# Weighted values of a two-layer attention block: split fp32r products against whole fp32 products in column halves

### Which function is being tuned?

```python
for e in range(E):                       # B, S, D = 8, 576, 512;  E, Hd = 4, 64
    q, k, v = x @ wq[e], x @ wk[e], x @ wv[e]
    scores = scale * (q @ k.transpose(0, 2, 1))
    scores = np.where(causal, -1000000000.0, scores)
    a = softmax(scores)
    ye = a @ v @ wo[e]                   # a @ v is what the change computes in another way
    out += (weight of expert e for this token, 0 if not chosen) * ye
```

### What was edited?

- V and the transposed weights stay whole fp32 (one copy by ScalarE); their low parts (a VectorE subtraction for each unit and each tile of V) are gone.
- For each tile of keys there is one fp32 product for each expert: 64 columns of weights, the pair's two experts in the lower and upper half of one PSUM tile, one after the other in the program. Before there were two fp32r products (pt_hi, pt_lo) with 128 columns for each expert, in two PSUM tiles.
- The sum of two halves (ScalarE copy otmp, VectorE add into ofull) is gone. The split of the outputs reads PSUM: ScalarE writes the high part and VectorE the low one, range by range; GpSimd's split is gone. OT is there twice.
- Both experts of a pair are weighed at one step of the program.

```diff
-        V = [sb(f"v{n}", [P, NT, E, P], F32R, st2) for n in range(2)]
+        V = [sb(f"v{n}", [P, NT, E, HD], F32, st2) for n in range(2)]
-        PT = [[sb(f"pt{h}_{x}", [P, 2, TILES_OF[SUBS[h][1] - 1], CHUNK[h]], F32R, st2) for x in ("hi", "lo")] for h in range(2)]
+        PT = [sb(f"pt{h}", [P, 2, TILES_OF[SUBS[h][1] - 1], CHUNK[h]], F32, st2) for h in range(2)]
...
-        WEIGH = {7: [(0, 0, 0), (0, 0, 1)], 12: [(0, 1, 0)], 13: [(0, 1, 1)], 16: [(1, 0, 0), (1, 0, 1)], UNITS + 3: [(1, 1, 0)], UNITS + 4: [(1, 1, 1)]}
+        WEIGH = {7: [(0, 0)], 12: [(0, 1)], 16: [(1, 0)], UNITS + 3: [(1, 1)]}
...
-            def split_out(st, shift, g, cols=slice(0, S), nth=None):
-                need2(pool, "othi_a", st, shift, (nth or g) + 1)
-                pool.tensor_tensor(OT[1][:, g, cols], OF[:, g, cols], plain(OT[0][:, g, cols]), ALU.subtract).then_inc(sems["otlo_g"], 1)
...
-            def low_half(st, shift, w, turn):
-                p, h, e = w
+            def sums_hi(st, shift, w, first, turn):
+                p, h = w
                 need2(act, "o_mm", st, shift, order_of(w, turn) + 1)
-                act.copy(otmp[:, e, 0 : CHUNK[h]], OB[e][HD:P, 0 : CHUNK[h]]).then_inc(sems["otmp_a"], 1)
+                if (st[1] + shift) >= 2:
+
+                    need2(act, "out_mm", st, shift - 2, NT)
+                act.copy(OT[(st[1] + shift) % 2][0][:, p, COLS[h]], OB[order_of(w, turn) % 2][:, 0 : CHUNK[h]]).then_inc(sems["othi_a"], 1)
...
-                        act.copy(kept(u, 0, turn), kept_from(u, turn)).then_inc(sems["pthi_a"], 1)
+                        act.copy(kept(u, turn), kept_from(u, turn)).then_inc(sems["pt_a"], 1)
...
-                    dve.tensor_tensor(to[:, x, :, HD:P], src[:, 0 : E * HD].rearrange("p (e c) -> p e c", e=E), plain(to[:, x, :, 0:HD]), ALU.subtract).then_inc(sems["vlo_v"], 1)
...
-            def add_halves(st, shift, w, first, turn):
-                p, h, e = w
-                need2(dve, "otmp_a", st, shift, order_of(w, turn) + 1)
...
-                dve.tensor_tensor(OF[e * HD : (e + 1) * HD, p, o : o + CHUNK[h]], OB[e][0:HD, 0 : CHUNK[h]], otmp[:, e, 0 : CHUNK[h]], ALU.add).then_inc(sems["osum_v"], 1)
+            def sums_lo(st, shift, w, turn):
+                p, h = w
+                need2(dve, "othi_a", st, shift, order_of(w, turn) + 1)
+                hi, lo = [x[:, p, COLS[h]] for x in OT[(st[1] + shift) % 2]]
+                dve.tensor_tensor(lo, OB[order_of(w, turn) % 2][:, 0 : CHUNK[h]], plain(hi), ALU.subtract).then_inc(sems["otlo_v"], 1)
...
-                        dve.tensor_tensor(kept(u, 1, turn), kept_from(u, turn), plain(kept(u, 0, turn)), ALU.subtract).then_inc(sems["ptlo_v"], 1)
...
-                    need2(pe, "ptlo_v", st, shift, u - far + 1)
+                    need2(pe, "pt_a", st, shift, u - far + 1)
...
-                v = V[(st[1] + shift) % 2]
-                terms = []
-                for j in range(TILES_OF[s1 - 1]):
+                v, tiles = V[(st[1] + shift) % 2], TILES_OF[s1 - 1]
+                for j in range(tiles):
                     at = (max(s0, 2 * j) - s0) * HQ
-                    terms += [(v[:, j, 2 * p + e, :], PT[h][x][:, e, j, at : CHUNK[h]], at) for x in range(2)]
-                for n, (l, r, at) in enumerate(terms):
-                    ins = pe.matmul(OB[e][:, at : CHUNK[h]], l, r, start=(n == 0), stop=(n == len(terms) - 1))
+                    for e in range(2):
+                        ins = pe.matmul(OB[nth % 2][e * HD : (e + 1) * HD, at : CHUNK[h]], v[:, j, 2 * p + e, :], PT[h][:, e, j, at : CHUNK[h]],
+                                        start=(j == 0), stop=(j == tiles - 1), skip_group_check=True)
                 ins.then_inc(sems["o_mm"], 1)
```

More of the change, by code:

```diff
@@ L127, in program @@
             wvg_in = sb("wvg_in", [P, KT, E * HD + E], F32, st)
-        OT = [sb(f"ot_{x}", [P, EP, SP], F32R, st2) for x in ("hi", "lo")]
+        OT = [[sb(f"ot0_{x}", [P, EP, SP], F32R, st2) for x in ("hi", "lo")]]
         sb("rest_of_raw", [P, 4 * KT * P + KT * (E * HD + E) - 2 * EP * SP], F32, st2)
@@ L150, in program @@
         rrec = sb("rrec", [P, 2, UNITS], F32, st2)
-        V = [sb(f"v{n}", [P, NT, E, P], F32R, st2) for n in range(2)]
+        V = [sb(f"v{n}", [P, NT, E, HD], F32, st2) for n in range(2)]
         PR = [sb(f"prob{s}", [P, P * TILES_OF[s]], F32, st2) for s in range(NS)]
-        PT = [[sb(f"pt{h}_{x}", [P, 2, TILES_OF[SUBS[h][1] - 1], CHUNK[h]], F32R, st2) for x in ("hi", "lo")] for h in range(2)]
-        OF = sb("ofull", [P, EP, S], F32, st2)
-        otmp = sb("otmp", [HD, 2, CHUNK[1]], F32, st2)
+        PT = [sb(f"pt{h}", [P, 2, TILES_OF[SUBS[h][1] - 1], CHUNK[h]], F32, st2) for h in range(2)]
+        OT.append([sb(f"ot1_{x}", [P, EP, SP], F32R, st2) for x in ("hi", "lo")])
         with ExitStack() as st:
@@ L232, in program @@
         for name, per in (
[L233 to L236, removed]
+            ("qk_mm", 8), ("v_mm", NT), ("s_mm", UNITS), ("p_t", UNITS), ("o_mm", 4), ("out_mm", NT),
+            ("qkhi_a", 8), ("v_a", NT), ("exp_a", UNITS), ("pt_a", UNITS), ("othi_a", 4), ("osb_a", NT), ("gexp_a", 1),
+            ("qklo_v", 8), ("lg_v", NT), ("gate_v", 13), ("nmax_v", UNITS), ("rrec_v", UNITS), ("otlo_v", 4),
+            ("yhi_g", KT), ("ylo_g", KT), ("pscale_g", UNITS),
         ):
@@ L256, in program @@
             FILL[9 + n] = ("OUT", n)
-        WEIGH = {7: [(0, 0, 0), (0, 0, 1)], 12: [(0, 1, 0)], 13: [(0, 1, 1)], 16: [(1, 0, 0), (1, 0, 1)], UNITS + 3: [(1, 1, 0)], UNITS + 4: [(1, 1, 1)]}
+        WEIGH = {7: [(0, 0)], 12: [(0, 1)], 16: [(1, 0)], UNITS + 3: [(1, 1)]}
         LAST_UNITS = [*range(SUBS[1][0], NS), *range(SUBS[1][0])]
-        WEIGH_LAST = {7: [(0, 0, 0), (0, 0, 1)], 12: [(0, 1, 0), (0, 1, 1)], 17: [(1, 1, 0), (1, 1, 1)], 21: [(1, 0, 0), (1, 0, 1)]}
+        WEIGH_LAST = {7: [(0, 0)], 12: [(0, 1)], 17: [(1, 1)], 21: [(1, 0)]}
         OUT_LAST, OUT_AT = [2, 3, 4, 0, 1], {20: [0], 21: [1, 2]}
@@ L305, in order_of @@
         def order_of(w, turn):
-            return 4 * w[0] + 2 * (1 - w[1] if turn and w[0] else w[1]) + w[2]
-        FIRST, SECOND = slice(0, CHUNK[0]), slice(CHUNK[0], S)
+            return 2 * w[0] + (1 - w[1] if turn and w[0] else w[1])
+        COLS = [slice(0, CHUNK[0]), slice(CHUNK[0], S)]
         def out_bank_last(i):
@@ L333, in turned, with kept @@
             return TB[:, at : at + weights_unit(n, turn)]
-        def kept(n, x, turn):
+        def kept(n, turn):
             s = unit(n, turn)[1]
@@ L339, in kept @@
             if s == NS - 1:
-                return PT[h][x][:, :, :, 2 * P : 2 * P + HQ].rearrange("p e j c -> p j e c")
+                return PT[h][:, :, :, 2 * P : 2 * P + HQ].rearrange("p e j c -> p j e c")
             at = s // 2 % 2 * P
-            return PT[h][x][:, s % 2, 0 : TILES_OF[s], at : at + P]
+            return PT[h][:, s % 2, 0 : TILES_OF[s], at : at + P]
         def kept_from(n, turn):
@@ L743, in batch @@
                         split_y(st, 2, n - 5)
[L744 to L747, removed]
                     if first and n == 14:
@@ L763, in _ @@
             batch((0, 7), last=True, more=False)
-            split_out((0, 7), 0, 1, SECOND, 1)
-            split_out((0, 7), 0, 1, FIRST, 2)
         @block.scalar
@@ L870, in fill_hi @@
                     need2(act, "v_mm", st, shift, x + 1)
-                    act.copy(V[(st[1] + shift) % 2][:, x, :, 0:HD], src[:, 0 : E * HD].rearrange("p (e c) -> p e c", e=E)).then_inc(sems["vhi_a"], 1)
+                    act.copy(V[(st[1] + shift) % 2][:, x], src[:, 0 : E * HD].rearrange("p (e c) -> p e c", e=E)).then_inc(sems["v_a"], 1)
                 if what == "OUT":
@@ L907, in batch @@
                     for w, shift in weighed(n - 1, first, last):
-                        low_half(st, shift, w, last and shift == 0)
+                        sums_hi(st, shift, w, first, last and shift == 0)
                     if last and n - 1 == 20:
@@ L916, in batch @@
                         if p or not first:
-                            need2(act, "o_mm", st, shift + p - 1, order_of((1 - p, half_of(s), 1), False) + 1)
-                        act.copy(kept(u, 0, turn), kept_from(u, turn)).then_inc(sems["pthi_a"], 1)
+                            need2(act, "o_mm", st, shift + p - 1, order_of((1 - p, half_of(s)), False) + 1)
+                        act.copy(kept(u, turn), kept_from(u, turn)).then_inc(sems["pt_a"], 1)
                     if n < UNITS:
@@ L924, in batch @@
                         act.activation(PR[s][:, 0:w], PR[s][:, 0:w], ACT.Exp, bias=nmax[:, n : n + 1], scale=-1.0, accum_out=rsum[:, n : n + 1]).then_inc(sems["exp_a"], 1)
-                    if n == 6 and not first:
-                        split_out(st, -1, 1, first)
                     if n == 0 and first:
@@ L930, in batch @@
                         gate_exp(st, 1)
[L931 to L934, removed]
             for kt in range(KT):
@@ L951, in _ @@
```

(57 more changed lines are left out.)

### What did one profiled run look like?

One profiled execution on the slowest core, in us unless ns is written; L12 is line 12 of the kernel. 1 busy time (PEld: TensorE's weight loads), 2 busy tenths in 40 slices (PEclk: granted clock), 3 DMA queues, 4 the chain that ended last, 5 costly groups with the idle time before them and its releaser, 6 DMA issues.

```text
span 1318.8 us, 20156 instructions
## 1 busy us (share of the span) xinstructions
PE 1284.7 (97%) x7498; PEld 1086.4 (82%) x7498; DVE 695.2 (53%) x1799; ACT 461.6 (35%) x1033; POOL 244.8 (19%) x267
## 2 busy tenths in 40 slices
PE   7999999999999999999999999999899999999997
PEld 7878888888888888888888888888798898898875
DVE  4674464464464464463563233115767766776663
ACT  3462121121121121122212111113566666666664
POOL 2541000000000000000000000014554544553231
PEclk8999999999999999999999999999899999999998
DMA  8741621711711712702701402503202102200101
GB/s 172 174 102 54 144 41 32 147 29 37 148 25 37 153 20 70 126 13 72 130 7 37 96 1 64 112 1 84 66 8 73 49 26 72 67 13 32 37 25 49
DMA packets 256703, 87.18 MB, mean 66 GB/s; under 512 B 199520, under 2 KB 244576, under 8 KB 256608
## 3 DMA queue, kind: packets, MB, share of 16 engines
q1 hardware_dynamic: 251920, 84.71, 27.9%
q10 hardware_dynamic: 4688, 1.18, 0.6%
HBM read 49.16 MB, written 19.92 MB: 52 GB/s over the span
## 4 chain that ended last, share of the span: by engine, by line
PE 90%; DVE 4%; ACT 2%; issue 2%; DMA 1%; POOL 1%; ACTq 0%; SPq 0%; DVEq 0%; POOLq 0%
PE hb L1326 30%; PE yb L1406 29%; PE sc L1326 14%; PE ob L1557 4%; PE tb L1539 4%; PE sc L1526 3%; PE pa L1343 3%; PE pa L1334 1%; DVE pt_lo L1290 1%; ACT pt_hi L919 1%; DMA vsb<-in_v_dram 1%; POOL prob L730 1%; DMA ksb<-in_k_dram 1%; PE pa L1355 0%; PE yb L1334 0%
## 5 line engine op out<-in xcount | busy, mean ns | idle before, releaser
L1121 DVE SCALAR_TENSOR_TENSOR hid_lo<-hb,hid_hi 128x512 fp32r<-128x512 f32 x144 | 99.6, 692 | 415.0 <-ACT hid_hi L802 415.0
L802 ACT ACTIVATE hid_hi<-hb 128x512 fp32r<-128x512 f32 x144 | 86.0, 597 | 625.4 <-PE hb L1326 625.4
L1326 PE MATMUL hb<-xn_hi,w_hi 128*128 128x512 f32 x576 | 230.3, 400 | 0.8 <-issue 0.8
L1406 PE MATMUL yb<-hid_hi,w_hi 128*128 128x512 f32 x576 | 227.2, 394 | 0.0
L1326 PE MATMUL hb<-xn_lo,w_hi 128*128 128x512 f32 x576 | 224.5, 390 | 0.0
L1326 PE MATMUL hb<-xn_hi,w_lo 128*128 128x512 f32 x576 | 224.5, 390 | 0.0
L1406 PE MATMUL yb<-hid_hi,w_lo 128*128 128x512 f32 x576 | 224.4, 390 | 0.0
L1406 PE MATMUL yb<-hid_lo,w_hi 128*128 128x512 f32 x576 | 224.0, 389 | 0.0
L1326 PEld LDWEIGHTS hb<-xn_hi,w_hi 128*128 128x128 f32 x576 | 108.2, 188 | 28.3 <-issue 4.7
L1326 PEld LDWEIGHTS hb<-xn_hi,w_lo 128*128 128x128 f32 x576 | 108.1, 188 | 23.1
L1326 PEld LDWEIGHTS hb<-xn_lo,w_hi 128*128 128x128 f32 x576 | 108.1, 188 | 23.0 <-issue 1.7
(11 more groups left out here) (207 smaller groups left out, 2199.3 us busy)
## 6 DMA issues: line engine op xcount, KB each, us to landing
qx<-in_q_dram SPq DMA_DIRECT2D x32, 288.0 KB, 5.3
ksb<-in_k_dram SPq DMA_DIRECT2D x8, 1024.0 KB, 5.6
stage<-in_moe_w_ch_dram SPq DMA_DIRECT2D x16, 512.0 KB, 3.8
xn_lo<-ksb SPq DMA_DIRECT2D x128, 64.0 KB, 2.0
y_scratch<-ysb SPq DMA_DIRECT2D x32, 256.0 KB, 3.0
ysb<-xsb SPq DMA_DIRECT2D x128, 64.0 KB, 2.1
out_dram<-osb SPq DMA_DIRECT2D x32, 256.0 KB, 2.0
y_in<-y_scratch SPq DMA_DIRECT2D x28, 288.0 KB, 3.7
```

What stands on the lines that cost most here:

```text
L802: act.activation(HID[f % 2][0][:], hb[f % 2][:], ACT.Relu).then_inc(sems["hhi_a"], 1)
L1121: dve.scalar_tensor_tensor(out=lo[:], in0=hb[f % 2][:], scalar=0.0, in1=plain(hi[:]), op0=ALU.max, op1=ALU.subtract).then_inc(sems["hlo_v" ...
L1326: ins = pe.matmul(dst, l, r, start=(n == 0), stop=(n == len(terms) - 1))
L1406: ins = pe.matmul(yb[j][:], l, r, start=(f == 0 and m == 0 and not first), stop=(f == FT - 1 and m == 2), skip_group_check=True)
```

### How fast was the old version?

| | before |
|---|---|
| time, median of 3 (range) | 1320.1 us (1319.05 to 1321.67) |
| profiled execution: its time, its span | 1320.64 us, 1318.8 us |
| busy share TensorE / VectorE / ScalarE / GpSimd | 97% / 53% / 35% / 19% |
| TensorE busy in 1040 to 1240 us (steady batches) | 49.3 to 49.7 of each 50 us |
| TensorE busy in 890 to 990 us (first batches) | 91.4 of 100 us |
| TensorE busy in 1290 to 1319 us (end) | 19.0 of 29 us, mean granted clock 0.82 of full |
| granted clock 945 to 955 us, and 1300 to 1310 us | 0.66, and 0.67 |
| wait of the output product for ot_lo (GpSimd) near the end | 1.9 us, once |

### Faster or slower?

Run time went down by 1.2%.

| | before | after |
|---|---|---|
| time, median | 1320.2 us | 1303.2 us (1301.34 to 1307.14) |
| ratio, 95% interval | | 0.9876 [0.9859, 0.9892] |
| span of the profiled execution | 1318.8 us | 1299.5 us |
| distance between batches, mean of five | 48.47 us | 47.33 us |

The kernel is 1.2% faster, 17.0 us between the medians. The two profiled executions differ by 19.3 us, for the one after is the fastest of its four; 1.0 us of the 19.3 lies ahead of the second part, where nothing was changed, and is not the change's.

The account below looks back on a forecast made before the run. TensorE was taken to bound the second part. Cheaper products (7 us), shorter waits near the end (4 us) and the first batches (1.5 us) summed to 12.5 us less: 1307.5 us, between 1299 and 1318.

Parts of the forecast that it names:

- The products: Second part, weighted values: the column halves overlap, a pair falls from 3.57 to about 3.1 us, 7 us in sixteen.
- The prediction's rival: Second part: long products of the two halves don't overlap, a pair takes 5.0 us and more, 1338 us; slower had 0.09.
- the 5 it was given: In the rival without overlap: 5 us won elsewhere, set against 23 us more for the products.
- the subtractions and copies that go count little there: Steady batches of the second part: TensorE is busy 49.3 to 49.7 of 50 us, so the sum hangs on the products.
- The end: TensorE's waits near the end, transposes for pt_lo and last output product for ot_lo: 4 us less, partly by less low clock.
- The first batches: First batches of the second part: 1.5 us less.

### Why was the prediction right, and where it was not?

The change made the kernel 17.0 us faster (1320.2 to 1303.2 us, ratio 0.9876); 1307.5 us was predicted, between 1299 and 1318.

**The main cause.** The time fell because three things changed together: the weighted values became cheaper on TensorE (3.01 instead of 3.57 us for a pair of experts), and two side chains that TensorE waits for went away, namely the subtraction of low parts on VectorE and the four operations from the products to the split outputs. The cheaper products alone don't make the kernel faster: with them, and both old chains around them in their old order, it took 1325.2 us, 0.4% more than before. So taking the chains away from around the new products is worth 22 us. With only the low parts put back it took 1314.6 us, some 10 us more than the changed kernel. With only the old output chain put back it took 1313.5 us, also 10 more, but in that kernel the sums of both experts stood at one step of the program, which by itself makes TensorE wait 0.8 us in each batch; with both chains and that order the time was 1333.2 us, 29 us more. How much the output chain costs alone in its old order was not run.

**The products.** It was predicted that the two experts overlap in the column halves and that a pair falls from 3.57 to about 3.1 us, 7 us in sixteen. The mechanism is shown: with one expert's products after the other's the second range took 3.87 us instead of 2.21 and the kernel 1328.9 us (one execution), slower than before. The prediction's rival, 1338 us without overlap, had the right direction and was 9 us too long: the short first range overlapped even so (0.81 us, so 4.68 us a pair and not 5.0, 5 us in sixteen), and the rest of the change won some 10 us, not the 5 it was given. The group fell by 0.56 to 0.59 us a pair, more than was predicted, but the transposes just ahead of the half-wide products take longer. In the mean of five batches, from start to start, the products fell by 1.18 us and the transposes rose by 0.42: net 0.76 us a batch, 6 us in eight.

The Trainium skill says on its page "TensorE: Matmul & The Clock Gate", section "Part 3: Packing small matmuls — row/col tiling", that products whose outputs lie in different column groups run at the same time, and has a measured gain of 2.38 for three groups of 32 columns. The traces here agree for two halves of 64, where the products alternate: 2.21 us against 3.87 one after the other, a gain of 1.75.

**The step that failed: "the subtractions and copies that go count little there".** That was read from busy shares (VectorE 53%, and 34.8 of 50 us in a steady batch) where it is a matter of who comes last at a hand-over. Two places show it. Before the change the transpose ahead of the second pair's second range waited 0.34 us for pt_lo, the low parts of the transposed weights, in every batch, and the output products ahead of it took 1.97 us where they take 1.47 now: that, and not the products, is the other part of the 1.14 us that a batch gained. And once the products are shorter, VectorE comes late more often: with the new products and both old chains a batch took 48.54 us, the old 48.47. There the products had fallen by the same 1.18 us a batch, the transposes had risen by 0.53, and the projections between them by 0.62, of which 0.42, in the batch compared, in the one stretch that now ends in a wait for the row maximum of VectorE (shown with 0.38 us). The other 0.2 us show no wait, and their cause was not looked for. The wait for pt_lo was there as before and cost nothing new. So the prediction put the batches' gain down to the products alone, and came near only because the longer transposes and the wait that went away nearly cancel: 1.14 us a batch measured, 0.9 predicted. That part is luck.

**The end.** Predicted was 4 us; from the last steady batch to the end the trace is 10.8 us shorter, some 1.6 us of it for the cheaper products of the last pairs. This term was the mis-sized one: it counted part of two waits (3.9 us of transposes for pt_lo and 1.9 us of the output product for ot_lo, the low part of the outputs), where all of TensorE's waits there fell from 9.6 to 4.0 us and the lost clock came back with them. The clock was measured by itself. Before, TensorE idled 1.7 us up to 1296.9 us, then worked at the lower level, and again after the wait of 1.9 us; granted clock 0.66 in 1296 to 1311 us. With unused products put into these gaps and nothing else changed the kernel before took 1316.1 instead of 1321.2 us (the clock stayed at 1.00 from 1283 us on, and from there to the end the trace was 4.2 us shorter). The chains were measured too: with only the low parts put back the end is 4.3 us longer than after the change, with only the output chain 4.5 us, with both 14.1 us. Both together cost more than the two costs added. The mean granted clock of the stretch fits with gaps that bring the clock down: 0.99 after the change, 0.97 with either chain, 0.88 with both, where TensorE's waits are 10.4 us; but that kernel was not run with its gaps filled. Each of these ends comes from one trace, and the four executions of the changed kernel differ by 5.8 us, the slower the lower their clock (0.997 to 0.991).

**The first batches.** 1.5 us were expected there and the trace is 1.7 us shorter to the second batch, but that agreement is partly luck. Up to 935 us the changed kernel had lost 0.8 us, with the granted clock at 0.83 in 910 to 920 us where it was 1.00 before. From there it won 2.6 us, and in 945 to 955 us it was the kernel before that ran at 0.66, against 1.00.

What stays open: how many products in a row of one half still let the other half overlap, and why transposes ahead of half-wide fp32 products take longer. Neither was tried.

### What carries over to other kernels?

When an engine at 99% gets less work, look at every wait and every near miss of the others before counting the gain: with both old chains put back around the new products, the whole gain of 1.14 us a batch was gone. An engine that is busy 70% of a stretch can still be the one that is last at a hand-over, and what stood in two steps of the program can be too much in one (a wait of 1.46 us a batch). Near the end, where little other work fills TensorE, idle time can be paid twice, since slow products may follow it: filling the gaps gave 5 us here. And where executions of one kernel differ by as much as a term of the sum (5.8 us after the change), read that term from more than one of them.

### What did the runs show of the hardware?

- Whole fp32 products of 64 columns of weights in alternating column halves overlap: 1216 columns for each of two experts take 2.21 us, where one expert alone, by the rate of 0.78 ns a column and record of products with 128 columns of weights, would need 1.90 us (an estimate). The second half costs 0.3 us.
- With all products of one half ahead of those of the other, two products each (384 columns) take no longer than alternating (0.81 against 0.80 us, where 1.20 us would be without overlap), and five each (1216 columns) hardly overlap at all (3.87 against 2.21 us).
- 23 unused products in TensorE's gaps made the kernel before 5 us faster (1316.1 against 1321.2 us): near the end the granted clock stayed at 1.00 where it had been 0.66.
- The idle time that the profile shows is not what a wait costs, since the ends of matmuls are modelled: a wait shown with 0.34 us made its stretch 0.5 us longer from start to start (1.97 against 1.47 us), one shown with 0.38 us made it 0.42 us longer.
